# GpSimd waits for its scatters and resets its record of transfers before the closing drain

## What was changed

```diff
             scatter(EXPERTS - 1)
+            for j in range(CT):
+                pool.wait_ge(scattered[j], 16 * EXPERTS)
+            pool.dma_reset()
```

## What the kernel has to compute

```python
def _moe2_ref(x, w_gate, w1, w2):
    N, D = x.shape                  # 3072, 512
    E = w_gate.shape[1]             # 8
    cap = N // E                    # 384
    ...
    for e in range(E):
        mask = assigned == e
        h = np.maximum(x[mask] @ w1[e], 0.0)
        out[mask] = h @ w2[e]
    return out.astype(np.float32)
```

## Where the time went without the edit

| | us |
|---|---|
| time, median of 3 runs | 936.05 (935.75 to 936.5) |
| the profiled execution, its own time | 937.1 |
| the profiled execution, its span in the trace | 935.3 |
| TensorE busy in the span | 924.5 (99%) |
| GpSimd busy in the span | 231.1 (25%) |
| granted TensorE clock, mean of the span | 0.999 |

### One profiled run, no edit

How to read it: one execution, slowest core, us unless ns; L and a number is a source line. 1 busy time by engine, 2 the same in 40 slices (tenths; PEclk the granted TensorE clock), 3 DMA queues, 4 the chain that set the end, 5 groups by cost and what they waited for, 6 DMA issues and landing times.

```text
span 935.3 us, 18539 instructions
## 1 busy us (share of the span) xinstructions
PE 924.5 (99%) x7461; PEld 749.0 (80%) x7461; DVE 515.9 (55%) x1218; ACT 296.0 (32%) x557; POOL 231.1 (25%) x216
## 2 busy tenths in 40 slices
PE   8999999999999999999999999999999999999997
PEld 6777777777787777777777777778999999999996
DVE  6775566565666466467676676762534434434420
ACT  3453444343443452010101010101443534534421
POOL 5232222222222000001110111001443552643611
PEclk9999999999999999999999999999999999999999
DMA  9996757666665478667676867284635645645500
GB/s 336 314 317 228 244 215 254 224 232 228 242 232 193 180 248 320 241 208 224 212 235 196 238 200 229 85 271 144 226 114 179 202 122 172 203 135 158 180 34 34
DMA packets 81317, 192.93 MB, mean 206 GB/s; under 512 B 8880, under 2 KB 17584, under 8 KB 81232
## 3 DMA queue, kind: packets, MB, share of 16 engines
q1 hardware_dynamic: 77200, 178.98, 56.9%
q0 software_dynamic: 3840, 12.59, 4.1%
q10 hardware_dynamic: 192, 0.19, 0.1%
HBM read 128.54 MB, written 63.18 MB: 205 GB/s over the span
## 4 chain that ended last, share of the span: by engine, by line
PE 93%; DVE 3%; DMA 2%; SPq 1%; issue 0%; ACT 0%; POOLq 0%; POOL 0%; DVEq 0%
PE bank L1062 28%; PE bank L1183 28%; PE bank L1240 14%; PE bank L1225 14%; PE bank L995 3%; PE bank L905 1%; PE bank L1203 1%; PE bank L929 1%; PE bank L864 1%; PE bank L893 1%; PE bank L1096 1%; DMA staging<-in_w_in 1%; DMA early_qT<-in_q_turned 1%; PE bank L965 0%; SPq L446 0%
## 5 line engine op out<-in xcount | busy, mean ns | idle before, releaser
L1062 PE MATMUL bank<-x,wi_hi 128*128 128x512 f32 x768 | 240.7, 395 | 0.0
L1062 PEld LDWEIGHTS bank<-x,wi_hi 128*128 128x128 f32 x768 | 141.7, 188 | 44.6 <-issue 10.9
L689 POOL TENSOR_TENSOR w_lo<-w_raw,w_hi 128x512 fp32r<-128x512 f32 x72 | 93.9, 1312 | 302.0 <-ACT w_hi L803 301.8
L1062 PE MATMUL bank<-x,wi_lo 128*128 128x512 f32 x384 | 149.6, 390 | 0.0
L1183 PE MATMUL bank<-wo_b,g_back 128*128 128x512 f32 x552 | 137.6, 399 | 0.0
L1311 DVE SCALAR_TENSOR_TENSOR u_sb<-u_sb,cst 128x512 f32<-128x512 f32 x96 | 77.9, 812 | 98.5 <-ACT u_sb L733 98.5
L803 ACT ACTIVATE w_hi<-w_raw 128x512 fp32r<-128x512 f32 x128 | 76.5, 636 | 158.1 <-DMA w_raw<-in_w 157.8
L733 ACT ACTIVATE u_sb<-bank 128x512 f32<-128x512 f32 x96 | 57.4, 598 | 184.1 <-PE bank L1062 182.0
L1183 PEld LDWEIGHTS bank<-wo_b,g_back 128*128 128x128 f32 x552 | 99.7, 189 | 19.0 <-issue 0.8
L1617 DVE TENSOR_TENSOR w_lo<-w_raw,w_hi 128x512 fp32r<-128x512 f32 x56 | 62.6, 1118 | 62.4 <-ACT w_hi L803 62.3
L1612 DVE SCALAR_TENSOR_TENSOR e_lo<-bank,e_hi 128x384 fp32r<-128x384 f32 x64 | 35.5, 554 | 99.7 <-ACT e_hi L841 99.7
(11 more groups left out here) (209 smaller groups left out, 1214.5 us busy)
## 6 DMA issues: line engine op xcount, KB each, us to landing
g_rows<-g_sb SPq DMA_DIRECT2D x96, 512.0 KB, 3.0
g_back<-g_rows SPq DMA_DIRECT2D x80, 512.0 KB, 4.0
w_raw<-in_w SPq DMA_DIRECT2D x128, 256.0 KB, 3.8
x_rows<-x SPq DMA_DIRECT2D x25, 256.0 KB, 5.0
g_back<-g_rows SPq DMA_DIRECT2D x16, 384.0 KB, 4.6
kT<-in_k_turned SPq DMA_DIRECT2D x22, 256.0 KB, 4.0
qT<-in_q_turned SPq DMA_DIRECT2D x22, 256.0 KB, 3.7
vin<-in_v SPq DMA_DIRECT2D x22, 256.0 KB, 4.1
```

The source lines that it names most:

```text
L689: pool.tensor_tensor(low, w_raw[:, (p * E_PIECES + n) % RAW, :], high.bitcast(F32), ALU.subtract).then_inc(w1_lo_done, 1)
L1062: last = pe.matmul(up[i % 2][:, :], w[:, t, fs], x[:, half, t, :], start=(t == 0 and n_ == 0), stop=(t == DT - 1 and n_ == 2))
```

## Timing with the edit

New time over old: 0.9983, so close to no change.

| | before | after |
|---|---|---|
| time, median of 16 runs each, us | 936.07 (935.11 to 937.18) | 934.34 (933.49 to 935.76) |
| ratio of after to before | | 0.9983, 95% interval 0.9977 to 0.999 |
| span of the profiled execution, us | 935.3 | 932.1 |
| start of the last scatter's issue, us | 930.11 | 928.66 |
| from there to the end of the span, us | 5.19 | 3.44 |

What follows compares the result with a forecast made beforehand. TensorE was taken to bound the kernel as a whole, GpSimd's closing drain its end. 936.05 less 2.2 us for the record plus 0.9 us for reset and closing drain gave 934.8 us, range 933.8 to 936.9.

Steps and rivals of the forecast that it cites:

- What sets the end: Kernel end: GpSimd's closing drain ends at 935.1 us, 2.2 us behind the scatters' landing; every engine's last event follows.
- The 2.2 us are time spent on the record of transfers: GpSimd's closing drain: 2.2 us beyond the landing go into going through its transfer record; clearing it saves them.
- Reset and closing drain together cost 0.9 us on the path: Kernel end: estimate of 0.9 us for both, bounded from some tens of ns to 2.2 us.
- The other side: Kernel end: any GpSimd drain costs a fixed 2.2 us, giving 938.2 us; slower by over 0.2% got chance 0.1.
- The size against 0.2%: Whole kernel: gain hardly above 2.2 us, 0.2% is 1.87 us; chance of faster by over 0.2% 0.3, within 0.6.

## Looking back

### Why the prediction was right, and which term was off

The main cause: GpSimd's plain drain goes through every transfer that GpSimd has issued since its record was last cleared, at 82 ns each, also those that landed long before. With 3, 24 and 48 transfers in the record it took 304, 2025 and 3985 ns behind the last landing. With 48 gathers and scatters the closing drain worked for 3985 ns behind the last issue, while the last scatter had landed some 1.8 us behind it; the other 2.2 us were bare at the end of the kernel. The reset drops the record in 0.3 us (some 0.3 us with 24 transfers in it, 284 ns with 45, 293 ns with 48), the closing drain then takes 40 ns, and the kernel goes from 936.07 to 934.34 us.

- *What sets the end.* It was said that GpSimd's closing drain ends last, 2.2 us behind the landing of the scatters, and that every engine's last event waits for it. Right: with the change it ends 0.4 us behind the landing, and the end of the span went with it.
- *The 2.2 us are time spent on the record of transfers.* Right in its mechanism, short in its size. With the three waits kept and the reset left out, so that nothing was in flight any more, the drain took 3985 ns and the kernel 937.84 us against 936.2 us of before, slower by 1.64 us. The price of the record was 4.0 us, and 1.8 us of it had been hidden beside the flight of the last scatters. This did not touch the sum, since the reset removes the hidden and the bare part alike.
- *Reset and closing drain together cost 0.9 us on the path.* This is the term that was mis-sized. It had no row and was put a little below the middle of its bounds, tens of ns and 2.2 us. The upper bound was wrong as well. With the waits kept and a plain drain in the reset's place, the two drains took 3985 and 34 ns, 4.0 us in all, and the kernel 938.55 us (one run): behind the waits the 1.8 us that had been hidden are bare too. That the reset would lie near the lower bound could be told from no row of before. Reset and closing drain measured 0.293 and 0.040 us, and the drain's end stands 0.4 us behind the landing, with the steps between them. With 0.4 in place of 0.9 the sum 936.05 - 2.2 + 0.4 gives 934.3 us; forecast were 934.8, measured 934.34.
- *The other side: a fixed price of any drain on GpSimd, so that two of them cost 2.2 us more.* It fell. A plain drain put behind the waits took 3985 ns, and the closing drain right behind it 34 ns. Its 938.55 us lie near the 938.2 us of that rival, but for another reason: one drain paid 4.0 us, not two of them 2.2 us each.
- *The size against 0.2%.* It was said that only an almost free reset would bring more than 1.87 us. With the reset behind the landing the gain is 1.73 us (interval of the ratio 0.9977 to 0.999, which leaves both sides of 0.2% open). The reset is almost free where it doesn't stand behind the landing: without GpSimd's waits it ran while the last scatters were in flight, and the kernel took 934.0 us against 936.2 us.

The waits that come with the reset bring nothing by themselves, and ahead of a plain drain they do harm, as they take away the 1.8 us in which its work was hidden. The Trainium skill ("VectorE: DVE Perf Modes", section "The DRAIN you can't avoid") puts the drains that the runtime adds ahead of and behind a kernel at about 12 ns, constant and on all five engines. The drains here are others, those at the end of the kernel's own block. SyncE's, with 7 ns, and GpSimd's over an empty record, with 34 to 46 ns, are small too; GpSimd's over a full record is not, with 3985 ns. A high count of transfers alone doesn't make a drain long: by the issue rows of the profile, added up, SyncE issued 497 of them in the kernel before, and its drain took 7 ns.

What a drain does for the 82 ns of each transfer, no row shows. All of GpSimd's transfers here are indirect ones of 128 rows of 2 KB; others were not tried, so whether the price goes by transfers, by rows or by bytes stays open.

### What to carry to other kernels

Where GpSimd has issued many transfers, read its drain at the end of the block against the last landing: a drain that outlasts the landing is time of the kernel, and it grows with the number of transfers since the record was last cleared, long landed ones included. Clear the record, best where GpSimd idles or beside the flight of the last transfers, and don't put a wait ahead of a plain drain, which serialises what had overlapped. Something (here SyncE) still has to wait for the last landing. In the kernels that clear the record early the later transfers had semaphores of their own; whether they need them was not tried. With the reset while the last scatters were in flight, SyncE's wait on their semaphores was still met, at 931.3 us.

### What the runs showed of the hardware

- A plain drain on GpSimd took 304, 2025 and 3985 ns with 3, 24 and 48 transfers in its record: 82 ns for each and some 60 ns besides. Transfers that landed long before count too: with 48 the first gather had been issued at 641.6 us, in the profile of before, and the drain worked behind 931 us.
- A reset took some 0.3 us with 24 transfers in the record, 284 ns with 45 and 293 ns with 48. A drain with nothing in the record took 34 to 46 ns.
- A reset waited for GpSimd's earlier instructions but not for the transfers' landing: put right behind the last scatter it was over at 929.8 us, and SyncE saw the landing at 931.3. A plain drain waited for the landing: with 3 transfers in the record it ended at 932.0 us, 0.1 us behind it.
- GpSimd's row of a scatter ends after 0.97 us, while the transfer lands 2.8 us after the issue; the row is not the transfer. The Trainium skill ("Perfetto Trace Analysis", section "DMA Instruction — SWDGE (GPSIMD)") says that this row ends when the descriptors have been generated, not when the data has moved. The trace agrees that the row ends well ahead of the landing, with 0.97 against 2.8 us; what GpSimd does in the 0.97 us it does not show.
